# Retention and routed experts: count product read before the score masks, second-width slot ids earlier, first transfers reordered

### Which function is being tuned?

```python
scores = (1.0 / np.sqrt(D_)) * np.matmul(q, k.transpose(0, 1, 3, 2))      # 4 x 8 heads, 576 x 64
Dmat = np.where(rel >= 0, gamma[:, None, None] ** rel[None, :, :], 0.0)
x = np.matmul(scores * Dmat, v)            # laid out as 2304 tokens x 512
logits = x @ w_gate                        # 8 experts
expert_idx = np.argmax(logits, axis=1)
gate_w = softmax(logits)[arange, expert_idx]
for i in range(N):                         # slots in order of token
    e = expert_idx[i]
    if counts[e] < capacity:               # capacity 576
        disp[e, counts[e]] = x[i]; pos[i] = counts[e]; counts[e] += 1; keep[i] = True
h = np.maximum(np.einsum('ecd,edf->ecf', disp, w1), 0.0)                  # 512 -> 1024
y = np.einsum('ecf,efd->ecd', h, w2)                                     # 1024 -> 512
out[i] = gate_w[i] * y[expert_idx[i], pos[i]] if keep[i] else 0
```

### What does the change do?

`place` is cut in two: `take_before`, the product that frees the bank, is called behind `copy_state` and ahead of the next chunk's masks; the rest of `place` stays behind the masks. For the last two groups the order becomes take, place, weigh. `take_second_slots` moves from the end of an expert to its middle. k and v of chunk 0 are sent ahead of the mask; the table is sent in two pieces, the k and state decays ahead of q and k of chunk 1, the rest (now with the q decays) behind it, and the waits follow.

```diff
-            sp.dma_start(table[:, :], table_in).then_inc(table_in_sem, 16)
+            sp.dma_start(table[:, 0:T_RANK], table_in[:, 0:T_RANK]).then_inc(decay_come, 16)
             load_qk(1)
+            sp.dma_start(table[:, T_RANK:], table_in[:, T_RANK:]).then_inc(table_in_sem, 16)
...
-            pool.wait_ge(table_in_sem, 16)
+            pool.wait_ge(decay_come, 16)
             for n in range(NCH):
+                if n == 1:
+                    pool.wait_ge(table_in_sem, 16)
                 scale_chunk(n)
...
+            act.dma_start(kv_raw[:, 0].rearrange("c a h d -> c a (h d)"), kv[0]).then_inc(kv_come[0], 16)
             act.dma_start(mask[:, :, :, :].rearrange("c u a i -> c (u a i)"), mask_in).then_inc(mask_come, 16)
-            act.dma_start(kv_raw[:, 0].rearrange("c a h d -> c a (h d)"), kv[0]).then_inc(kv_come[0], 16)
...
-            def place(r):
+            def take_before(r):
 
                 first, last = ROUTED[r]
                 dve.wait_ge(before_made, r + 1)
                 dve.tensor_tensor(mine[:, first:last, :], before_ps[r], onehot[:, first:last, :], ALU.mult
                                   ).then_inc(before_taken, 1)
+
+            def place(r):
+
+                first, last = ROUTED[r]
                 dve.wait_ge(before_taken, r + 1)
                 link(dve.tensor_reduce(l_max[:, first:last], mine[:, first:last, :], AX.X, ALU.add))
                 dve.tensor_copy(row_of[:, first:last], l_max[:, first:last]).then_inc(rows_made, 1)
 
             dve.wait_ge(mask_come, 16)
             mask_scores(0)
-            dve.wait_ge(table_in_sem, 16)
+            dve.wait_ge(decay_come, 16)
...
             for n in range(NCH):
+                if n == 1:
+                    dve.wait_ge(table_in_sem, 16)
                 copy_state(n)
+                for r, (first, last) in enumerate(ROUTED):
+                    if n == last + 1:
+                        take_before(r)
                 if n + 1 < NCH:
                     mask_scores(n + 1)
                 for r, (first, last) in enumerate(ROUTED):
                     if n == last:
                         pick_expert(r)
                         add_seen(r)
-                    if n == last + 1 or n == last == NCH - 1:
+                    if n == last + 1:
                         weigh(r)
                         place(r)
+                    if n == last == NCH - 1:
+                        take_before(r)
+                        place(r)
+                        weigh(r)
                 if n in w_split:
                     split_lo(w_split[n])
             pick_expert(len(ROUTED) - 1)
+            take_before(len(ROUTED) - 1)
+            place(len(ROUTED) - 1)
             weigh(len(ROUTED) - 1)
-            place(len(ROUTED) - 1)
...
                     split_lo(e * GROUPS + f + SLOTS)
-                    if f == DC - 1 and e > 0:
-                        scale_y1(e - 1)
+                    if f == DC - 1:
+                        if e > 0:
+                            scale_y1(e - 1)
+                        take_second_slots(e)
...
-                take_second_slots(e)
```

More of the change, by code:

```diff
@@ L30 @@
 FILL = TOKENS // C * D // FILLS
-T_QD = 0
-T_KD = T_QD + PAIRS * C
+T_KD = 0
 T_SD = T_KD + PERIOD * HEADS
@@ L42 @@
 T_ID = T_AT + E * (NA + NB)
-T_WG = T_ID + NCH
-T_ALL = T_WG
+T_QD = T_ID + NCH
+T_ALL = T_QD + PAIRS * C
 def starts():
@@ L61, in shape_constants @@
     head_of = np.repeat(pair.T, DH, axis=0)
-    t[:, T_QD:T_KD] = (head_of[:, :, None] ** at / np.sqrt(DH)).reshape(C, -1)
+    t[:, T_QD:T_ALL] = (head_of[:, :, None] ** at / np.sqrt(DH)).reshape(C, -1)
     base = np.array(starts())
@@ L76, in shape_constants @@
     t = t.astype(np.float32)
-    t[:, T_ID:T_WG] = np.arange(TOKENS, dtype=np.int32).reshape(NCH, C).T.view(np.float32)
+    t[:, T_ID:T_QD] = np.arange(TOKENS, dtype=np.int32).reshape(NCH, C).T.view(np.float32)
     turn = np.zeros((C, DC, TURN), np.float32)
@@ L189, in retention_moe @@
         y_ps, y2_ps, xs_ps, xs2_ps, second_ps = bank[4:7], bank[4:6], [bank[7], *bank[4:6]], bank[4:6], bank[6:8]
-        q_decay = table[:, T_QD:T_KD].rearrange("c (a i) -> c a i", a=PAIRS)
+        q_decay = table[:, T_QD:T_ALL].rearrange("c (a i) -> c a i", a=PAIRS)
         k_decay = table[:, T_KD:T_SD].rearrange("c (n h) -> c n h", h=HEADS)
@@ L194, in retention_moe @@
         place_of = table[:, T_AT:T_ID].rearrange("c (e g) -> c e g", e=E)
-        token_id = table[:, T_ID:T_WG].bitcast(i32)
+        token_id = table[:, T_ID:T_QD].bitcast(i32)
         mask_come = sem("mask_come")
@@ L199, in retention_moe @@
         turn_come = sem("turn_come")
+        decay_come = sem("decay_come")
         ids_set = sem("ids_set")
```

### Where does the old version spend its time?

How to read it: one execution, slowest core, us unless ns; L and a number is a source line. 1 busy time by engine, 2 the same in 40 slices (tenths; PEclk the granted TensorE clock), 3 DMA queues, 4 the chain that set the end, 5 groups by cost and what they waited for, 6 DMA issues and landing times.

```text
span 390.7 us, 8696 instructions
## 1 busy us (share of the span) xinstructions
PE 342.6 (88%) x2881; PEld 320.3 (82%) x2882; DVE 219.3 (56%) x475; ACT 169.9 (43%) x333; POOL 146.8 (38%) x140
## 2 busy tenths in 40 slices
PE   5997959789786669976999999999999999999990
PEld 2997858778752669976999999999999998999980
DVE  1445656563651527644565576667667667577740
ACT  2343304122221426453446555556556555556630
POOL 3644636574255300523044132422523523501314
PEclk9899969898999969999899999999999999999997
DMA  8766958697352958943164454645545545540101
GB/s 312 285 240 242 317 201 288 228 322 254 113 198 89 334 195 293 337 153 137 70 210 162 141 163 160 219 136 198 201 149 207 200 150 196 177 152 2 61 1 54
DMA packets 23350, 73.71 MB, mean 189 GB/s; under 512 B 5642, under 2 KB 5642, under 8 KB 23312
## 3 DMA queue, kind: packets, MB, share of 16 engines
q1 hardware_dynamic: 15696, 57.40, 41.8%
q0 software_dynamic: 7328, 14.81, 11.0%
q10 hardware_dynamic: 288, 1.05, 0.7%
HBM read 63.79 MB, written 19.19 MB: 212 GB/s over the span
## 4 chain that ended last, share of the span: by engine, by line
PE 82%; issue 9%; DMA 3%; DVE 2%; ACT 1%; POOL 1%; POOLq 1%; ACTq 0%; DVEq 0%
PE bank L556 19%; PE bank L560 17%; PE bank L558 17%; PE bank L486 5%; PE bank L452 5%; PE bank L435 5%; PE bank L473 5%; PE bank L463 3%; PE bank L543 3%; PE bank L548 2%; DMA kv_raw<-in_kv 2%; DVE w_lo L807 1%; DMA x_gat<-x_rows,fetch_row 1%; ACT w_hi L677 1%; DMA x_rows<-x_nat,row_of 1%
## 5 line engine op out<-in xcount | busy, mean ns | idle before, releaser
L556 PE MATMUL bank<-m_hi,w_hi 128*128 x512 | 157.2, 307 | 15.8 <-issue 11.3
L558 PE MATMUL bank<-m_hi,w_lo 128*128 x512 | 154.1, 301 | 0.0
L560 PE MATMUL bank<-m_lo,w_hi 128*128 x512 | 154.0, 301 | 0.0
L556 PEld LDWEIGHTS bank<-m_hi,w_hi 128*128 128x128 f32 x512 | 97.5, 191 | 20.9 <-issue 20.7
L807 DVE TENSOR_TENSOR w_lo<-w_raw,w_hi 128x512 fp32r<-128x512 f32 x128 | 88.6, 692 | 38.4 <-ACT w_hi L677 38.2
L558 PEld LDWEIGHTS bank<-m_hi,w_lo 128*128 128x128 f32 x512 | 97.6, 191 | 0.0
L560 PEld LDWEIGHTS bank<-m_lo,w_hi 128*128 128x128 f32 x512 | 97.5, 190 | 0.0
L677 ACT ACTIVATE w_hi<-w_raw 128x512 fp32r<-128x512 f32 x128 | 80.3, 627 | 20.6 <-PE bank L560 19.6
L363 POOL DMA_INDIRECT x_gat<-x_rows,fetch_row x24 | 27.6, 1149 | 96.0 <-DVE slot_gate L910 88.4
L948 DVE SCALAR_TENSOR_TENSOR m_lo<-bank,m_hi 128x384 fp32r<-128x384 f32 x64 | 35.7, 557 | 48.7 <-ACT m_hi L731 48.7
L731 ACT ACTIVATE m_hi<-bank 128x384 fp32r<-128x384 f32 x64 | 31.5, 492 | 59.8 <-PE bank L560 59.8
(11 more groups left out here) (78 smaller groups left out, 340.2 us busy)
## 6 DMA issues: line engine op xcount, KB each, us to landing
w_raw<-in_weights SPq DMA_DIRECT2D x64, 512.0 KB, 3.3
qk_raw<-in_qk SPq DMA_DIRECT2D x18, 512.0 KB, 5.4
kv_raw<-in_kv SPq DMA_DIRECT2D x17, 512.0 KB, 6.2
out<-zeros SPq DMA_DIRECT2D x8, 576.0 KB, 6.4
x_gat<-x_rows,fetch_row POOLq DMA_INDIRECT x40, 3.8
out<-y_nat,slot_id POOLq DMA_INDIRECT x40, 2.7
mask<-in_mask ACTq DMA_DIRECT2D x1, 512.0 KB, 4.8
kv_raw<-in_kv ACTq DMA_DIRECT2D x1, 512.0 KB, 7.2
```

The source lines that it names most:

```text
L556: pe.matmul(dst[:, 0:n], w_hi[slot][:, k, :], m_hi[:, row, cols].rearrange("p a n -> p (a n)"), start=(k == 0), stop=False)
L558: pe.matmul(dst[:, 0:n], w_lo[slot][:, k, :], m_hi[:, row, cols].rearrange("p a n -> p (a n)"), start=False, stop=False)
L560: last = pe.matmul(dst[:, 0:n], w_hi[slot][:, k, :], m_lo[:, row, cols].rearrange("p a n -> p (a n)"), start=False, stop=(k == DC - 1))
```

### What were the times without the change?

| | |
|---|---|
| median of 3 runs | 392.9 us (391.08 to 393.96) |
| profiled execution | 392.57 us, span 390.7 us |
| busy | PE 342.6 us (88%), DVE 219.3 (56%), ACT 169.9 (43%), POOL 146.8 (38%) |
| mean granted clock of TensorE | 0.954 of full speed |
| DMA | 73.71 MB, mean 189 GB/s |

### What happened to the run time?

Faster: a run takes 5.7% less time than it did.

The changed kernel took 371.28 us (median of 4 runs, 369.24 to 372.29) against 393.43 us of the kernel before, run beside it (391.08 to 396.26). The ratio is 0.943, 95% interval 0.935 to 0.951. A later comparison on one chip gave 372.70 against 391.71 us, ratio 0.954 (0.946 to 0.961). 376.0 us had been forecast, with 371.5 to 382.5 as range: the direction was right, the first figure lies 0.2 us under the range and the second inside it. Ratios leave disturbed runs out and medians do not, so the two can differ by some us.

The account below looks back on a forecast made before the run. TensorE's own work was taken to set the first stage's pace, broken by five stalls. The terms summed as 392.9 - 20 + 4.5 - 2 = about 375.5 us, given as 376.0, range 371.5 to 382.5.

Parts of the forecast that it names:

- Waits and slow matmuls: First stage, ends of five routing groups: TensorE's stalls (12.9 us) and slow products behind four (some 7.5 us) go, -20 us.
- Transfers too late: First stage: without pauses it asks for about 345 GB/s, highest slice 322, so some transfers come late, +2 us.
- The end of the kernel: Kernel's end: GpSimd's second scatter, drain and issue (3.6 us) run under the matmuls, last results set the end, -2 us.
- Stores and gate of the last groups: Behind the first stage: six last row stores' rows come later, +2 us; last group's late gate and q decays, under +0.5.
- The start: Start of the kernel: a gain of 0.3 us at most, not counted in the sum.

### Why was the prediction right in its mechanism and too cautious in its size?

The main cause of the gain is that TensorE no longer waits, at the end of five routing groups, for a bank that VectorE emptied only behind the masks. With this part alone the kernel took 377.5 us against 390.8 us. In the traces the first stage fell from 96.8 to 78.2 us with the full change, and to 80.3 us with this part alone.

- **Waits and slow matmuls, forecast 20 us.** The chain of waits gave 12.9 us of waiting, and products behind the waits that took twice their usual time were put at 7.5 us. Both were right: TensorE's idle time in the stage fell from 12.9 to 1.3 us and its products took 7.0 us less. With TensorE fed products with zeros in the same waits, the waits stayed and the stage was still 7.0 us shorter (89.8 us), at a granted clock of 1.00 instead of 0.91. So the slow products were a consequence of idling: 4.40 us idle, then 0.54 of full clock for the next products. It did not follow every wait: behind the first one, of 2.00 us, the products ran at their usual speed (1.13 and 0.93 us), behind the last one, of 2.00 us too, they did not (2.04 and 1.59 us). The Trainium skill, TensorE: Matmul & The Clock Gate, section "What's actually happening", calls the lower clock the default from which activity releases the array; the trace agrees so far, with a granted clock of 0.54 behind the 4.40 us of idling and 1.00 again from 58.51 us on, after 5.46 us of unbroken products. Of the 4.40 us themselves 2.4 us came from a small VectorE operation that GpSimd held up (told of at the end), which the forecast took for a part of the late take; a take ahead of that operation removes both.
- **Transfers too late, forecast +2 us.** This step failed. The highest slice of the page, 322 GB/s, was taken as near the limit, and 345 GB/s of demand as more than it. The changed stage moved 300 GB/s on average, slices of 344 to 370 GB/s occur in it, and TensorE waited for none of its q, k or v. A slower landing (6.9 instead of 6.2 us for k and v) shows in GpSimd, which waited 14.2 us for q, k and v instead of 8.7 us, and went no further. In its place VectorE was late: TensorE lost 1.2 us in two waits for it, and 1.3 us in the whole stage. So the stage came out at -12.9 - 7.0 + 1.3 = -18.6 us, near the forecast 18 us.
- **The end of the kernel, forecast -2 us.** This term was mis-sized. GpSimd's last second-width scatter, a drain and an issue were 3.6 us on the chain, and the last results were thought to take 1.6 us of that back, by setting the end themselves. They took nothing back: the stretch from the last products to the end fell by 3.6 us, from 11.45 to 7.82 us, and by as much with the early ids alone (7.86 us).
- **Stores and gate of the last groups, forecast +2 to +2.5 us.** About right: the six last row stores, closer behind one another, were to hold up the stretch between the stages. It grew by 3.1 us in the profiled execution and by 1.2 us in a repeat of the same kernel. In both the stores land after 4.0 to 4.2 us (median) instead of 2.9 us.
- **The start, forecast 0.3 us at most and nothing in the sum.** This term was the furthest off: the traces differ by 2.1 us. Of these 0.4 us are shown to be the order of the work. The other 1.7 us are the granted clock of the first products, which was 0.68 in the kernel before (scores of chunk 1 took 1.96 us instead of 1.09 us) and 1.00 in the changed one. It was 1.00 in all four traces with the transfers reordered and in one of the four without, so the forecast may have missed an effect of the order on the clock; that cause stays open.

The sum was 17.5 us, and the two profiled spans differ by 20.5 us. By stretches the missing 3.0 us are 2.1 us at the start, 1.6 us at the end and 0.6 us in the first stage, less 0.6 us between the stages (3.1 against 2.5) and 0.7 us in the experts, for which nothing had been put. Its rounding to 376.0 us took 0.5 us more. The kernel before alone spread from 388.4 to 396.3 us over all its runs, and the change's medians were 371.3 and 372.7 us; so that the first lies 0.2 us under the range and the second in it is luck. The low bound of 371.5 us was closer to the sum than the missed terms and that spread allowed.

### What carries over to other kernels?

When one engine waits for another to empty a buffer, find the one small operation that frees it and put that ahead of the long ones; the rest of its work can stay behind. Count such a wait of TensorE at more than its length: the five waits here cost 12.9 us and the products behind four of them 7.0 us more. And a peak rate read from a kernel that pauses is no ceiling for transfers (322 GB/s in the first stage before, up to 370 GB/s after); look at whether the consumer waits for them, and how far ahead they are sent.

### What did the runs show of the hardware that had not been expected?

- A VectorE operation on 128x3 elements took 2.57 us instead of 0.17 us, from 50.10 to 52.67 us in the kernel before. It began within GpSimd's scaling of k (49.77 to 50.80) and ended with the second of the two memsets behind it (52.64). It stands ahead of the operation that empties the bank (the take), so the wait at chunk 8, the second of the five, was 4.40 us. With the transfers reordered alone it began 0.12 us before the scaling of k (47.98 against 48.10), with the second ids early alone 0.02 us before it (54.58 against 54.60): there it took 0.17 us, and the wait at chunk 8 was 2.00 instead of 4.40 us. The hold is not gone then but falls on a later operation, behind the take: the conversion of the row numbers (row_of) took 2.33 us with the transfers reordered alone, 2.86 us with TensorE kept busy and 2.50 us in the repeat of the change, and 0.40 us with the ids early alone, where it was held only until the scaling of k ended (55.65). With the transfers reordered alone the reciprocal and the reduction between the two ran beside the scaling of k in their usual 0.18 us. The Trainium skill, SBUF — State Buffer, section "Who interferes with whom", has VectorE and GpSimd share a pair of ports as an exclusive lock, in which the later one blocks until the first finishes. The trace agrees, with one thing more: the one that waited here stayed blocked over three GpSimd instructions in a row (1.03, 1.00 and 0.94 us).
- The clock at the start can differ between executions of the same instructions: up to the first product with the state the kernel before and the kernel with only the early take are the same, and the stretch ahead of it showed a granted clock of 0.68 in the one and 1.00 in the other. TensorE had stood idle for 2.3 us just before in the first and for 1.9 us in the second.
